# Second perceptron of an attention and two-layer kernel: a block of the down-projection moves from behind the fourth product to behind the second

## The edit

Before, one block stands behind the second product, one behind the fourth and two behind the fifth. After, two stand behind the second and two behind the fifth, so that the third, fourth and fifth product follow one another. The blocks, their order among themselves and the waits of every instruction stay as they were, and so do the instructions of the other engines.

```diff
-EARLIER_BLOCKS = {2: 1, 4: 1, 5: 2}
+EARLIER_BLOCKS = {2: 2, 5: 2}
 BLOCKS_AT_FIRST = ({1: 3, 5: 2, 7: 3}, {5: 3, 7: 1})
```

## The computation

```python
scores = scale * np.matmul(q_c, k_c.transpose(0, 1, 2, 4, 3))
attn = exp(scores - max) / sum                # per chunk of 64, 8 batches x 8 heads
x = np.matmul(attn, v_c)  ->  4608 x 512

h = x @ w_in_a                               # first perceptron
x = np.maximum(h, 0.0) ** 2 @ w_out_a

h = x @ w_in_b                               # second perceptron
g = np.where(h >= 1, h, np.where(h <= -1, 0.0, (h + 1) ** 2 / 4))
out = g @ w_out_b                            # 4608 x 512, float32
```

## Baseline

| | |
|---|---|
| median of 3 runs | 1596.57 us (1595.97 to 1596.69) |
| profiled execution: time, span | 1596.51 us, 1594.7 us |
| busy share of the span: PE, PEld, DVE, ACT, POOL | 99%, 83%, 68%, 48%, 16% |
| granted TensorE clock over the span | 1.00 |
| chain that ended last | PE 98%, DVE 1% |
| of it by line: L705, L709, L635, L689, L692 | 25%, 25%, 24%, 15%, 7% |

### Its profile

The page is one execution under the profiler, slowest core; times in us unless marked ns, Lnnn a source line. Parts: engine busy times, 40 slices in busy tenths (PEclk is TensorE's granted clock), DMA queues, the critical chain, the costliest instruction groups (busy, mean ns, idle before and its releaser), DMA issues.

```text
span 1594.7 us, 26225 instructions
## 1 busy us (share of the span) xinstructions
PE 1585.3 (99%) x9582; PEld 1324.3 (83%) x9582; DVE 1089.4 (68%) x2044; ACT 762.7 (48%) x1722; POOL 249.2 (16%) x322
## 2 busy tenths in 40 slices
PE   8999999999999999999999999999999999999999
PEld 6888888888888888888888888888888888888887
DVE  5778776667677666663146777777777777777765
ACT  5554444444344444434455454545454545555543
POOL 5644031120404010000342000000000000000000
PEclk9999999999999999999999999999999999999999
DMA  8534131231313221200435353434353433444341
GB/s 194 142 88 120 34 113 50 64 93 41 119 24 110 54 77 37 67 15 2 139 102 182 106 158 106 152 91 154 106 159 106 140 118 117 127 133 132 106 132 54
DMA packets 174508, 162.11 MB, mean 102 GB/s; under 512 B 117280, under 2 KB 123424, under 8 KB 172080
## 3 DMA queue, kind: packets, MB, share of 16 engines
q0 software_dynamic: 44448, 96.54, 20.4%
q1 hardware_dynamic: 127280, 63.26, 14.2%
q10 hardware_dynamic: 2656, 0.66, 0.2%
HBM read 133.17 MB, written 27.26 MB: 101 GB/s over the span
## 4 chain that ended last, share of the span: by engine, by line
PE 98%; DVE 1%; DMA 0%; issue 0%; ACT 0%; SPq 0%; DVEq 0%
PE banks L705 25%; PE banks L709 25%; PE banks L635 24%; PE banks L689 15%; PE banks L692 7%; PE banks L805 1%; PE banks L817 1%; DMA shared<-in_k_dram 0%; PE banks L646 0%; DVE prob_sum L1326 0%; PE banks L793 0%; DVE score_max L1300 0%; DVE prob_sum_inverse L1352 0%; DVE hidden_in_parts L1473 0%; SPq L405 0%
## 5 line engine op out<-in xcount | busy, mean ns | idle before, releaser
L709 PE MATMUL banks<-w_out_split,hidden_split 128*128 128x512 f32 x1728 | 441.6, 392 | 0.0
L705 PE MATMUL banks<-hidden_split,w_out_split 128*128 128x512 f32 x1728 | 418.1, 391 | 0.0
L635 PE MATMUL banks<-x_t_split,w_in_split 128*128 128x512 f32 x1716 | 409.3, 389 | 0.0
L705 PEld LDWEIGHTS banks<-hidden_split,w_out_split 128*128 128x128 f32 x1728 | 322.7, 188 | 67.6 <-issue 0.3
L635 PEld LDWEIGHTS banks<-x_t_split,w_in_split 128*128 128x128 f32 x1716 | 322.0, 188 | 66.8
L709 PEld LDWEIGHTS banks<-w_out_split,hidden_split 128*128 128x128 f32 x1728 | 304.0, 188 | 48.1
L1063 ACT ACTIVATE banks<-banks 128x512 f32<-128x512 f32 x144 | 84.6, 587 | 376.2 <-PE banks L635 375.0
L1398 DVE TENSOR_TENSOR hidden_split<-banks,hidden_split 128x512 fp32r<-128x512 f32 x144 | 99.5, 691 | 210.5 <-ACT banks L1068 209.4
L1136 ACT COPY hidden_in_parts<-banks 128x512 f32<-128x512 f32 x288 | 169.1, 587 | 140.8 <-PE banks L692 139.2
L689 PE MATMUL banks<-x_t_split,w_in_split 128*128 128x512 f32 x720 | 225.1, 394 | 0.2 <-DVE hidden_in_parts L1473 0.2
L1473 DVE TENSOR_TENSOR hidden_in_parts<-banks,hidden_in_parts 128x512 f32<-128x512 f32 x216 | 149.2, 691 | 82.0 <-ACT hidden_in_parts L1136 56.2
(11 more groups left out here) (101 smaller groups left out, 1347.3 us busy)
## 6 DMA issues: line engine op xcount, KB each, us to landing
w_in_split<-w_in_sums_split POOLq DMA_DIRECT2D x72, 1024.0 KB, 5.5
mlp_out_t<-stage SPq DMA_DIRECT2D x9, 1024.0 KB, 3.9
v_and_probs_t<-mlp_out_t SPq DMA_DIRECT2D x9, 1024.0 KB, 4.8
shared<-in_q_dram SPq DMA_DIRECT2D x68, 128.0 KB, 3.0
shared<-in_k_dram SPq DMA_DIRECT2D x68, 128.0 KB, 3.2
v_and_probs_t<-in_v_dram SPq DMA_DIRECT2D x66, 128.0 KB, 3.1
w_in_sums_split<-stage POOLq DMA_DIRECT2D x16, 512.0 KB, 3.0
out_dram<-stage SPq DMA_DIRECT2D x8, 1024.0 KB, 6.6
```

The costliest lines, as they stand in the source:

```text
L635: last = nc.tensor.matmul(h_ps[:, bank, :], w_in[:, kt, w, cols], x_t[:, par, x, kt, :], start=(kt == 0 and w == HI and x == HI), stop=(kt ...
L705: last = nc.tensor.matmul(acc[:, j, :], w_out[:, of_w, w, cols], hid[:, half, x, :], start=first, stop=end)
L709: last = nc.tensor.matmul(acc[:, j, :], hid[:, half, w, cols], w_out[:, of_w, x, :], start=first, stop=end)
```

## Timing with the edit

Change in run time: +1.1%.

| | before | after |
|---|---|---|
| median | 1596.29 us (4 runs) | 1613.83 us (4 runs, 1613.59 to 1614.38) |
| profiled execution's span | 1594.7 us | 1611.8 us |
| PE busy, matmuls | 1585.3 us, 9582 | 1601.9 us, 9582 |
| ratio | | 1.011, 95% interval 1.0098 to 1.0123 |

A forecast was written before the change was run, and what follows sets the result against it. The prediction took TensorE to set the time in the second perceptron. A stall of 0.33 us in each of 70 slice pairs adds 23.1 us to 1596.6 us, 1619.7 us, predicted as 1620 us, range 1608 to 1628.

The forecast's parts named there:

- That TensorE sets the time, and that the move adds no work to it: Second perceptron: TensorE's products and blocks follow one another every 0.69 to 0.70 us; moving a block adds and removes nothing.
- That ScalarE's copy of the third product's sum ends 1.48 us after that product began: Bank shared by third and fifth product: the copy runs 1410.40 to 1410.99, 0.59 us, and the fifth waits for it.
- That the fifth product's first weight load is held, and not only its matmul: Load due at 1.15 us can't start before 1.48 us plus handoff; if only the matmul is held, 1606 to 1611 us.
- The size of the stall: Fifth product due at 1.38 us, starting at 1.62 to 1.81 us: TensorE idles 0.24 to 0.43 us, say 0.33 us.
- The handoff from ScalarE to TensorE: From the end of the third sum's copy to the fifth product's weight load: 0.03 to 0.10 us.
- The way from the load to its matmul: From the fifth product's first weight load to its matmul: 0.11 to 0.23 us.
- That an engine without slack wins nothing back: TensorE over 70 of the 72 slice pairs: 0.33 us lost in each, 23 us in all, none of it won back.
- The strongest way to another outcome: Copy and handoff over as the fourth product drains, so the order costs nothing: 1596.6 us; chance of the same time 0.06.

## Afterwards

### Why the prediction was right, and which of its terms was too large

The prediction was 1620 us in a range of 1608 to 1628 us; the kernel took 1613.8 us, against 1596.3 us before.

**The cause.** Moving the block laid bare a wait that it had covered. The third and the fifth product of each pair sum up in one PSUM bank, and the fifth may start only when ScalarE has copied the third's sum out. TensorE would now reach the fifth product 1.38 us after the third began, but starts it at 1.64 us. In the changed kernel the load of its weights is held by the copy in 70 more places than before (73 against 3). With the fifth and sixth product in a bank of their own, and the new order kept, the kernel took 1596.7 us instead of 1613.8 us: the whole loss is that wait. That run leaves out what the first and third product add to those two sums; the same edit in the old order took 1595.7 us, so the other bank gives nothing by itself.

**That TensorE sets the time, and that the move adds no work to it.** Right. With the wait gone, three products in a row and two blocks in a row cost nothing measurable (ratio to the kernel before 1.0002, interval 0.9993 to 1.0012).

**That ScalarE's copy of the third product's sum ends 1.48 us after that product began.** Right to the hundredth: 1424.67 against 1423.19 us. The copy moved with its product. When ScalarE copied only half of the columns (0.37 instead of 0.59 us, the other half left out), 14.6 of the 17.5 us came back.

**That the fifth product's first weight load is held, and not only its matmul.** Right: it started at 1424.72 us, 0.05 us behind the copy and 1.53 us after the third product began. In the run with a bank of its own, where it had no copy to wait for, it started 1.27 us after the third product (1411.82 against 1410.55 us), with its matmul at 1411.93 us. The Trainium skill ("TensorE: Matmul & The Clock Gate", "Step-by-step: what each phase is for") says that weight loads are pulled ahead of matmuls in flight. The traces agree where nothing is waited for, with loads 0.11 to 0.23 us ahead of their matmuls; and they show that a load which stands behind a wait in the program isn't pulled ahead of that wait: it came at 1.53 us, not at 1.27 us.

**The size of the stall.** This is the term that was too large. The prediction had 0.24 to 0.43 us and took 0.33; the loss was 17.5 / 70 = 0.25 us per pair, at the lower end. It had two uncertain parts, and taking the middle of both made 23 us of 17.5. The handoff from ScalarE to TensorE was put at 0.03 to 0.10 us, with the 0.10 us of ScalarE to VectorE as the upper end; it took 0.05 us. The way from the load to its matmul was put at 0.11 to 0.23 us, the 0.23 us being the fifth product's lead before the change, and "as now" was carried over to the new order. That was the avoidable part. Before the change the fifth product stood behind the block's matmuls of 512 columns. After it, it stands behind the fourth product's narrow ones, and there the lead was half as long already in the trace of before, where the fourth product stood behind the third's narrow ones:

```profile
1410.08 0.31 PEld L689 LDWEIGHTS banks<-x_t_split,w_in_split 128*128 128x128 f32 x2
1410.20 0.63 PE L689 MATMUL banks<-x_t_split,w_in_split 128*128 128x512 f32 x2
```

That is 0.12 us, and with it as the upper end the stall would have been put at 0.24 to 0.32 us. With a bank of its own the fifth product had 0.11 us in the new order, and behind the held load its worked-out start, 1424.83 us, is 0.11 us too. So 1.48 + 0.05 + 0.11 = 1.64 us, less 1.38 us, is 0.26 us. For the same reason the prediction had the load due at 1.15 us, where 1.27 us was measured without the wait; its sum doesn't use that figure.

**That an engine without slack wins nothing back.** Right, to the hundredths that the records give: 70 times 0.26 us is 18.2 us, and 17.5 us were lost. The addition of the fourth product came at 1.59 us behind the third product's start, but in the run with the fifth product's own bank it came as late and nothing was lost.

**The strongest way to another outcome** was that the copy and handoff would be over in time, so that the order costs nothing. They were 0.26 us too late. How narrow that is: with one of the block's three matmuls (0.23 us) left between the fourth and fifth product, the kernel took 1598.7 us; with the block between the third and the fourth instead, 1596.4 us.

### What to carry to other kernels

Where two matmul groups share a PSUM bank that another engine must empty between them, add up the latency of the link (end of the group, copy, handoff, weight load) and compare it with the work that stands in between; here 0.89 us to the copy, 0.59 us copy, 0.05 us handoff and 0.11 us to the matmul, 1.64 us in all, against 2.08 us of work before and 1.38 us after. As long as the work is longer, blocks can be moved within the gap for nothing; once it is shorter, a saturated engine loses the difference every time, 70 times 0.25 us here. With nothing left between the fifth and the sixth product, which share the bank too, that link alone held the sixth up by 0.94 us in each pair and the kernel took 1668.2 us, so look first for the two groups with the least between them.

### What the runs showed that was not expected

TensorE can stall 70 times and show no idle time in its matmul records: busy time rose by 1601.9 - 1585.3 = 16.6 us at the same 9582 matmuls, close to the whole loss. Two things fill the gap of about 0.25 us. The first matmul behind the wait is recorded from the start of its weight load, so that two matmuls show 0.73 us instead of 0.61 to 0.63. And the modelled end of the matmuls ahead lies late: in the stalled pair they are shown until 1424.35 + 0.39 = 1424.74 us, past the load's start at 1424.72. Without the wait they reach 1411.70 + 0.39 = 1412.09 us, 0.16 us into the fifth product's record. The group's row, from 930 us to the end, shows the first of the two, 7.4 us, before and then after (line, count | busy us, mean ns | idle before):

```profile
L689 PE MATMUL banks<-x_sums_split,w_in_split 128*128 128x512 f32 x252 | 77.6, 389 | 0.0
```

```profile
L689 PE MATMUL banks<-x_sums_split,w_in_split 128*128 128x512 f32 x252 | 85.0, 418 | 0.0
```

The handoff from ScalarE to a weight load on TensorE took 0.04 to 0.05 us in each stalled pair that was looked at, about half of the 0.10 us from ScalarE to VectorE in the kernel before (a copy over at 1413.06 us, the addition from 1413.16). A copy of 256 columns from PSUM took 0.37 us and one of 512 columns 0.59 us.
